# Strassen's seven block products for eight in the up projections of the first token group

### What does this kernel compute?

```python
scores = scale * q @ k^T ; attn = (scores * Dmat) @ v        # B=4, H=8, S=576, D=64
x = attn reshaped to [2304, 512]
a = x @ w_a ; b = x @ w_b                                    # w_a, w_b: [512, 1536]
x = (a * b) @ w_out                                          # w_out: [1536, 512]
logits = x @ w_gate + modality_bias[modality_id] ; e = argmax
out[rows of e] = gate * (relu(x[rows of e] @ w1[e]) @ w2[e]) # E=8, w1: [512, 1024]
```

### Which lines change?

For the first group, the 512 inputs are cut in two halves of two chunks, the 768 tokens in two halves, and [w_a | w_b] in two columns. The resulting 2x2 by 2x2 block product (eight block products of 6 matmuls each) is computed by the Strassen-Winograd scheme from seven (P1 to P7). POOL makes three sums of weight blocks (plus one in place) for every block of 128 hidden columns, 256 elements a partition each, and four sums of blocks of x once, 768 elements a partition each. ACT and DVE split those sums too: the seven blocks of x are split inside the retention passes, after passes 2 to 12; the low parts that each pass made of its own x remain for the third group alone. ACT copies three partial results a step from PSUM, DVE does four additions and two multiplications a step. The down product of the block before is done in two runs of nine matmuls, between P5 and P7 and between P3 and P4. The rows of the second group are stored as plain fp32 and split during the first group's steps. The gate weights in all partitions (`wg_all`) are loaded after the first group's last down product, where before it was at the group's start. The second and third group otherwise work as before, with the weight splits of a and b in one instruction of 1024 elements for two of 512.

```diff
+PRODUCTS = 7
+X_SLOT = 4 * 2 * (KD // 2) * HALF
+X11, X21, X22, T1, T2, T3, T4 = range(PRODUCTS)
+P1, P6, P5, P7, P3, P4, P2 = range(PRODUCTS)
+WEIGHT_OF = (0, 5, 4, 6, 2, 3, 1)
+X_OF = (X11, T2, T1, T3, X22, T4, X21)
...
-    def first_product(pe, m):
-        pe.wait_ge(s_wh, 1)
-        pe.wait_ge(s_wl, 1)
-        made = [(w, part, t) for t in range(KD) for w, part in ((wh, 0), (wh, 1), (wl, 0))]
-        for n, (w, part, t) in enumerate(made):
-            last = pe.matmul(bank[m][:, 0:HALF], w[0][m][:, P * t:P * t + P], x[:, 0, part, t, 0:HALF],
-                             start=(n == 0), stop=(n == len(made) - 1))
-        last.then_inc(s_b if m else s_a, 1)
...
+    def weight_sums(pool, F, par, landed):
+        pool.wait_ge(s_raw[par], landed)
+        A11, A12, A21, A22, S1, S2, S3 = (raw_up[par][:, 2 * P * i:2 * P * i + 2 * P] for i in range(PRODUCTS))
+        pool.tensor_tensor(S3, A11, A21, ALU.subtract).then_inc(s_sum, 1)
+        pool.tensor_tensor(S1, A21, A22, ALU.add).then_inc(s_sum, 1)
+        pool.wait_ge(s_sum, 4 * F + 1)
+        pool.tensor_tensor(S2, A22, S3, ALU.subtract).then_inc(s_sum, 1)
+        pool.wait_ge(s_sum, 4 * F + 3)
+        pool.tensor_tensor(A21, A12, S2, ALU.subtract).then_inc(s_sum, 1)
...
+    def high_raw(act, F, par, landed):
+        act.wait_ge(s_raw[par], landed)
+        act.activation(wh_up[par][:, 0:512], raw_up[par][:, 0:512], ACT.Copy).then_inc(s_wh1, 1)
+    def high_sums(act, F, par):
+        act.wait_ge(s_sum, 4 * F + 4)
+        act.activation(wh_up[par][:, 512:], raw_up[par][:, 512:], ACT.Copy).then_inc(s_wh, 1)
+    def low_raw(dve, F, par):
+        dve.wait_ge(s_wh1, F + 1)
+        dve.tensor_tensor(wl_up[par][:, 0:512], raw_up[par][:, 0:512], wh_up[par][:, 0:512].bitcast(F32), ALU.subtract)
+    def low_sums(dve, F, par):
+        dve.wait_ge(s_wh, F + 1)
+        dve.tensor_tensor(wl_up[par][:, 512:], raw_up[par][:, 512:], wh_up[par][:, 512:].bitcast(F32),
+                          ALU.subtract).then_inc(s_wl, 1)
...
+    def product(pe, par, n, ps, start, stop):
+        s, last = WEIGHT_OF[n], None
+        for c in range(KD // 2):
+            at = slice(2 * P * s + P * c, 2 * P * s + P * c + P)
+            for w, part in ((wh_up, 0), (wh_up, 1), (wl_up, 0)):
+                last = pe.matmul(ps[:, 0:HALF], w[par][:, at], xs[:, X_OF[n], part, c, :],
+                                 start=(start and last is None), stop=(stop and c == 1 and w is wl_up),
+                                 skip_group_check=True)
+        last.then_inc(s_p, 1)
...
+    def keep_p1(act, F, par, A):
+        act.wait_ge(s_p, PRODUCTS * F + 1)
+        act.activation(p1[par][:, :], A[:, 0:HALF], ACT.Copy).then_inc(s_c, 1)
+    def keep_p6(act, F, B):
+        act.wait_ge(s_p, PRODUCTS * F + 2)
+        act.activation(p6[:, :], B[:, 0:HALF], ACT.Copy).then_inc(s_c, 1)
+    def keep_v(act, F, A):
+        act.wait_ge(s_p, PRODUCTS * F + 3)
+        act.activation(v_sum[:, :], A[:, 0:HALF], ACT.Copy).then_inc(s_c, 1)
+    def add_c22(dve, F, B):
+        dve.wait_ge(s_p, PRODUCTS * F + 4)
+        dve.wait_ge(s_c, 3 * F + 3)
+        dve.tensor_tensor(v_sum[:, :], B[:, 0:HALF], v_sum[:, :], ALU.add).then_inc(s_d, 1)
...
+    SPLIT_HIGH = {2: (X11,), 4: (X21,), 8: (X22,), 9: (T3,), 10: (T1, T2), 11: (T4,)}
+    SPLIT_LOW = {3: (X11,), 5: (X21,), 9: (X22,), 10: (T3,), 11: (T1, T2), 12: (T4,)}
+    ORDER = [i for n in sorted(SPLIT_HIGH) for i in SPLIT_HIGH[n]]
+    COPIED = {X11: 2, X21: PAIRS, X22: 2 * PAIRS}
+    SUMMED = {T1: 1, T3: 2, T2: 3, T4: 4}
+    def block_high(act, i):
+        if i in COPIED:
+            act.wait_ge(s_xh, COPIED[i])
+        else:
+            act.wait_ge(s_t, SUMMED[i])
+        act.activation(xs[:, i, 0, :, :], blocks[i] if i in blocks else x_sums[i][:, :, :], ACT.Copy).then_inc(s_xsh, 1)
+    def block_low(dve, i):
+        dve.wait_ge(s_xsh, ORDER.index(i) + 1)
+        if i in (T1, T2):
+            dve.wait_ge(s_t, SUMMED[i] + 2 if i == T1 else SUMMED[T4])
+        dve.tensor_tensor(xs[:, i, 1, :, :], blocks[i] if i in blocks else x_sums[i][:, :, :],
+                          xs[:, i, 0, :, :].bitcast(F32), ALU.subtract).then_inc(s_xsl, 1)
+    def row_sums(pool, n):
+        (x11, x12), (x21, x22) = halves
+        if n == 12:
+            pool.wait_ge(s_xh, 2 * PAIRS - 2)
+            pool.tensor_tensor(x_sums[T1][:, :, :], x12, x11, ALU.subtract).then_inc(s_t, 1)
+            pool.wait_ge(s_xh, 2 * PAIRS)
+            pool.tensor_tensor(x_sums[T3][:, :, :], x22, x12, ALU.subtract).then_inc(s_t, 1)
+        if n == 13:
+            pool.wait_ge(s_t, 1)
+            pool.tensor_tensor(x_sums[T2][:, :, :], x22, x_sums[T1][:, :, :], ALU.subtract).then_inc(s_t, 1)
+            pool.wait_ge(s_t, 3)
+            pool.tensor_tensor(x_sums[T4][:, :, :], x21, x_sums[T2][:, :, :], ALU.subtract).then_inc(s_t, 1)
...
+            row_sums(pool, n)
...
+        for par in range(2):
+            strassen["weight_sums"](pool, par, par, 32)
...
             if n == ALL - 3:
-                first_high(act)
+                act.wait_ge(s_xsl, PRODUCTS)
+                strassen["high_raw"](act, 0, 0, 32)
+                strassen["high_sums"](act, 0, 0)
+                act.wait_ge(s_rawo[0], 16)
+                strassen["out_high"](act, 0)
+            if n == ALL - 2:
+                strassen["keep_p1"](act, 0, 0, bank[0])
+                strassen["keep_p6"](act, 0, bank[1])
+            if n == ALL - 1:
+                strassen["keep_v"](act, 0, bank[0])
             if n >= 0:
                 b, j = n // PAIRS, n % PAIRS
                 act.wait_ge(s_o, n + 1)
                 for g, rows, cols in pieces(b):
-                    last = act.activation(x[:, g, 0, j, rows], wide[:, cols], ACT.Copy)
+                    to = (x_first, x_second, x[2][0])[g]
+                    last = act.activation(to[:, j, rows], wide[:, cols], ACT.Copy)
                 last.then_inc(s_xh, 1)
+            for i in SPLIT_HIGH.get(n, ()):
+                block_high(act, i)
             if n == ALL - 2:
-                up_high(act, 1)
+                act.wait_ge(s_qd, ALL - EARLY)
+                act.wait_ge(s_kd, ALL)
+                strassen["high_raw"](act, 1, 1, 32)
+                strassen["high_sums"](act, 1, 1)
...
+            if n == ALL - 1:
+                strassen["add_c22"](dve, 0, bank[1])
+            if n >= LATE:
                 b, j = n // PAIRS, n % PAIRS
                 dve.wait_ge(s_xh, n + 1)
                 for g, rows, cols in pieces(b):
-                    last = dve.tensor_tensor(x[:, g, 1, j, rows], wide[:, cols], x[:, g, 0, j, rows].bitcast(F32),
-                                             ALU.subtract)
-                last.then_inc(s_xl, 1)
+                    if g == 2:
+                        dve.tensor_tensor(x[2][1][:, j, rows], wide[:, cols], x[2][0][:, j, rows].bitcast(F32),
+                                          ALU.subtract).then_inc(s_xl, 1)
+            for i in SPLIT_LOW.get(n, ()):
+                block_low(dve, i)
...
-                pe.wait_ge(s_xl, n)
+                pe.wait_ge(s_xh, n)
+            if n > LATE:
+                pe.wait_ge(s_xl, n - LATE)
...
-            if n >= ALL - 2:
-                first_product(pe, n - (ALL - 2))
+            if n == ALL - 2:
+                pe.wait_ge(s_wl, 1)
+                pe.wait_ge(s_xsl, PRODUCTS)
+                strassen["product"](pe, 0, P1, bank[0], True, False)
+                strassen["product"](pe, 0, P6, bank[1], True, False)
+            if n == ALL - 1:
+                pe.wait_ge(s_c, 1)
+                strassen["product"](pe, 0, P5, bank[0], False, False)
+                pe.wait_ge(s_c, 2)
+                strassen["product"](pe, 0, P7, bank[1], False, False)
...
+        def strassen_step(Fi, Fp, par, where, f):
+            if where == "first":
+                high_second(Fi, par)
+                return
+            A, B = (ps_a, ps_b) if par == 0 else (ps_b, ps_a)
+            opening = where == "second"
+            if not opening:
+                act.wait_ge(s_hid, 2 * Fi - 2)
+            strassen["keep_p1"](act, Fi, par, A)
+            high_first(Fi - 1, 1 - par)
+            if where != "last":
+                strassen["high_raw"](act, Fi + 1, 1 - par, 32 * (Fp + par + 1))
+            act.wait_ge(s_hl, 2 * Fi - 1)
+            strassen["keep_p6"](act, Fi, B)
+            if where != "last":
+                strassen["high_sums"](act, Fi + 1, 1 - par)
+            strassen["keep_v"](act, Fi, A)
+            if where == "last":
+                split_up(Fi + 1, Fp + par, 1 - par, True)
+            split_down(Fi, Fp, par)
+            if where == "middle" and par == 0:
+                second_rows(f // 2 - 1)
+            high_second(Fi, par)
...
+        for F in range(2, FB):
+            strassen["weight_sums"](pool, F, F % 2, 32 * (F // 2 + 1))
+        pool.wait_ge(s_x1l, KD)
         for i in range(TILES):
```

(148 more changed lines are left out.)

239 lines of the change are left out of this document (138 added, 101 removed).

### Where does the old version spend its time?

The page is one execution under the profiler, slowest core; times in us unless marked ns, Lnnn a source line. Parts: engine busy times, 40 slices in busy tenths (PEclk is TensorE's granted clock), DMA queues, the critical chain, the costliest instruction groups (busy, mean ns, idle before and its releaser), DMA issues.

```text
span 777.3 us, 14656 instructions
## 1 busy us (share of the span) xinstructions
PE 767.8 (99%) x4983; PEld 704.4 (91%) x4985; DVE 428.3 (55%) x925; ACT 224.8 (29%) x427; POOL 86.5 (11%) x122
## 2 busy tenths in 40 slices
PE   9999999999999999999999999999999999999996
PEld 6888999999999999999999999999989898998984
DVE  3566644233333488888467888886773532444221
ACT  2333323223233323322234223234102421422111
POOL 3553000000000000000002000000022122130211
PEclk9999999999999999999999999999999999999999
DMA  9998241221212121212453221231215332150000
GB/s 208 233 226 175 69 150 46 77 65 57 81 42 79 43 82 40 81 44 77 136 177 96 67 71 50 81 144 61 83 58 174 136 109 95 42 188 13 29 27 16
DMA packets 102094, 72.45 MB, mean 93 GB/s; under 512 B 46366, under 2 KB 87710, under 8 KB 101920
## 3 DMA queue, kind: packets, MB, share of 16 engines
q1 hardware_dynamic: 82928, 51.77, 24.8%
q0 software_dynamic: 4544, 16.33, 6.2%
q10 hardware_dynamic: 14576, 3.74, 2.8%
HBM read 63.14 MB, written 9.74 MB: 94 GB/s over the span
## 4 chain that ended last, share of the span: by engine, by line
PE 94%; SPq 3%; DMA 1%; issue 1%; DVE 0%; ACT 0%; POOL 0%; DVEq 0%; ACTq 0%; POOLq 0%
PE wide L1420 37%; PE bank L1439 19%; PE bank L2101 14%; PE bank L265 13%; PE bank L748 2%; PE wide L813 2%; SPq L510 1%; PE wide L780 1%; PE bank L803 1%; DMA v_nat<-in_v_dram 1%; PE wide L313 1%; PE bank L713 1%; PE wide L1451 1%; PE bank L718 1%; SPq L526 1%
## 5 line engine op out<-in xcount | busy, mean ns | idle before, releaser
L1420 PE MATMUL wide<-x,wh 128*128 128x384 f32 x1120 | 284.9, 335 | 0.2 <-DVE hid L1145 0.2
L1420 PEld LDWEIGHTS wide<-x,wh 128*128 128x128 f32 x1120 | 203.2, 188 | 3.7 <-DVE hid L1145 0.6
L1420 PE MATMUL wide<-x,wl 128*128 128x384 f32 x560 | 187.6, 335 | 0.0
L1420 PEld LDWEIGHTS wide<-x,wl 128*128 128x128 f32 x560 | 105.1, 188 | 0.0
L1020 ACT ACTIVATE hh<-hid 128x384 fp32r<-128x384 f32 x72 | 37.8, 526 | 189.5 <-DVE hid L1145 189.5
L1145 DVE TENSOR_TENSOR hid<-wide,a_sb 128x384 f32<-128x384 f32 x70 | 39.3, 561 | 96.8 <-PE wide L1420 82.3
L1439 PE MATMUL bank<-wh,hl 128*128 128x512 f32 x216 | 84.8, 393 | 0.0
L1439 PE MATMUL bank<-wl,hh 128*128 128x512 f32 x216 | 84.7, 392 | 0.0
L1439 PE MATMUL bank<-wh,hh 128*128 128x512 f32 x216 | 84.6, 391 | 0.0
L265 PE MATMUL bank<-xTh,expert_whl 128*128 128x384 f32 x320 | 82.1, 334 | 0.0
L2101 PE MATMUL bank<-expert_whl,hTh 128*128 128x512 f32 (+1 forms) x256 | 79.8, 392 | 0.0
(11 more groups left out here) (302 smaller groups left out, 946.2 us busy)
## 6 DMA issues: line engine op xcount, KB each, us to landing
expert_raw<-in_moe_w_dram SPq DMA_DIRECT2D x12, 1024.0 KB, 5.3
raw<-in_moe_w_a_dram SPq DMA_DIRECT2D x36, 256.0 KB, 3.3
raw<-in_moe_w_b_dram SPq DMA_DIRECT2D x36, 256.0 KB, 3.8
raw<-in_moe_w_out_dram SPq DMA_DIRECT2D x36, 256.0 KB, 2.7
q_nat<-in_q_dram SPq DMA_DIRECT2D x16, 256.0 KB, 6.0
k_nat<-in_k_dram SPq DMA_DIRECT2D x29, 128.0 KB, 5.5
x_rows<-x POOLq DMA_DIRECT2D x2, 1548.0 KB, 7.6
v_nat<-in_v_dram ACTq DMA_DIRECT2D x22, 128.0 KB, 5.4
```

The source lines that it names most:

```text
L1420: last = pe.matmul(ps[:, 0:HALF], w[par][m][:, P * t:P * t + P], x[:, g, part, t, cols], start=(k0 == 0), stop=(k0 == 3 * KD - 1))
```

### How long did it take before?

| what | value |
|---|---|
| time, median of 3 runs | 778.68 us (778.3 to 780.35) |
| span of the profiled execution | 777.3 us |
| PE busy | 767.8 us, 99% of the span |
| DVE busy | 428.3 us, 55% |
| ACT busy | 224.8 us, 29% |
| POOL busy | 86.5 us, 11% |
| PE share of the chain that ended last | 94% |
| granted PE clock | 9 tenths or more in all 40 slices |
| retention passes and first products | about 24 to 94 us of the span |
| first group's later steps | about 94 to 248 us |

### What happened to the run time?

New time over old: 1.0296, so slower.

| kernel | median us | range | runs |
|---|---|---|---|
| before | 779.39 | 778.3 to 780.35 | 4 |
| changed | 801.91 | 801.52 to 803.14 | 4 |

The ratio of changed to before is 1.0296 (95% interval 1.0281 to 1.0311): 22.5 us slower, where 7 us faster was forecast and 776.5 us was the upper end of the range. The profiled execution's span is 799.7 us (777.3 before).

The account below looks back on a forecast made before the run. PE was taken to bound the kernel where the change acts. From 778.7 us, 12.5 off in the steps, 4.7 added in retention and 0.5 for joints gave 771.4; the prediction was 771.5 us, range 767.5 to 776.5.

Parts of the forecast that it names:

- A step was to be 1.04 us shorter: First group's 12 steps: PE makes 42 matmuls for 48, taking off 1.04 us each, 12.5 us in all.
- In the steps no wait was expected: First group's steps: ACT's copies and DVE's additions, 0.75 to 0.8 us with signals, fit inside a block product of 1.04 us.
- the joints at the first group's start and end: Start and end of the first group: an allowance of 0.5 us lost there.
- In the retention passes PE was to wait 4.7 us for ACT: Retention passes: seven ACT copies splitting x, 0.8 us each, less 0.15 us slack in six passes, cost PE 4.7 us.
- The named way to the other side: First group's steps: DVE's addition freeing P1's bank comes over 1 us late each step, about 784 us; chance of slower 0.08.
- the sum itself, 778.7 - 12.5 + 4.7 + 0.5: Whole kernel: starting time less the steps' gain, plus the retention waits and the joints, giving 771.4 us.

### Why was the prediction wrong?

The main cause of the measured outcome is where DVE's code came to lie. The change left DVE's program ten instructions shorter in front of the experts' loop over the units, and in its new place the loop waited for code 2.2 to 6.3 us at a time. With nothing but 24 idle semaphore increments put ahead, which move that code back past the old place, the changed kernel took 778.0 us for 801.9. The kernel before, with all its eight products but with each block's two splits of w_a and w_b on DVE merged to one instruction, took 803.3 us for 778.8, and with the increments 779.5. So about 24 us of the outcome have nothing to do with the seven products.

The difference of the two profiled spans, 22.4 us, adds up so; the last three rows, 24.0 us, belong to the code waits:

| where | us |
|---|---|
| first group: 11.49 us a step for 12.46, from its first products on | -11.1 |
| retention passes: PE waits for ACT's tail copy, six times | +4.0 |
| first group's second step: PE waits behind DVE's setup | +2.3 |
| remainder up to the second group's start | +0.2 |
| second group: 4.24 us for 24 products, 4.18 before | +1.4 |
| one stretch of 3.4 us at 1.2 GHz for 2.4, at 548 us (16 matmuls in 4.45 us, 2.88 before) | +1.6 |
| code wait of 6.3 us in the experts' second unit, mostly hidden by products under way | +0.7 |
| code waits at the last units, up to the last store: PE waits 2.8 us and then works 3.4 us at 1.2 GHz | +4.5 |
| from the last store to the end: 23.2 us, 4.4 before | +18.8 |

Point by point:

- A step was to be 1.04 us shorter, since PE bounds it and makes 42 matmuls for 48. Right in mechanism, and nearly in size: 0.97 us, 11.1 us of 12.5 in the whole group. In the fastest version (770.9 us, with the increments and both pieces of work moved as told below), making one product twice brought a step from 11.49 to 12.53 us. The 0.07 us that are missing came with cutting a step's products and down products into more runs; that was seen, not tested.
- In the steps no wait was expected, though narrowly, with DVE busy for 8 to 9 us of each. Right for all steps but the second one; DVE is busy 9.0 of 11.5 us in a middle step.
- 0.5 us was put down for the joints at the first group's start and end. Too small: the second step alone lost 2.3 us, and its cause was not among the terms. The setup of the routing tables, eight small DVE instructions over 2.1 us, had been free in the kernel before, where PE waited for nobody there. In the changed kernel it takes 3.9 us, most of it beside POOL's new sums, and stands before the addition that ACT and then PE wait for. With it moved to the second group the kernel took 775.7 us for 778.0.
- In the retention passes PE was to wait 4.7 us for ACT. Right: 4.0 us in six waits, and the copy of 768 elements took 0.85 us for an estimate of 0.8. With the copies moved to where ACT is idle in the next pass the time fell by 3.3 us, to 774.75.
- The named way to the other side, DVE's addition coming over 1 us late in every step, for 784 us, did not happen. The loss came by a way that the forecast did not name.
- The step that failed is the sum itself, 778.7 - 12.5 + 4.7 + 0.5. It took everything outside the touched stretches as unchanged. The place of each engine's code was not one of its terms, and the experts, the last quarter of the span, got no chance at all of changing; there the code waits cost 24 us.
- The range of 767.5 to 776.5 us was too narrow for the rest as well: even with the code back in a good place, 778.0 us lies 1.5 us above it and 6.6 us above the sum. The steps gave 1.4 us less than forecast, the second step took 1.8 us more than the joints' 0.5, the second group 1.4 us, the retention passes 0.5 us less. About 1.6 us more is an estimate from the clock: in the ten timed runs of that kernel, the two with a mean granted clock of 0.997 took 776.2 and 777.1 us, the eight with 0.995 or 0.996 took 777.6 to 778.6 us, so that most seem to have a stretch at 1.2 GHz such as the one at 548 us. Nearly 1 us stays open.

On the mechanism. The waits sit between branches of the loop, one or two code packets move in each, and their number (58 to 60 for 18 to 20 over the whole kernel) goes with the loss in each kernel that has it. In the turns that have no unit left, DVE executes only the loop's head, a branch about halfway and the loop's end; each is followed by such a wait. Moving the loop by 256 instructions left the time as it was, 801.7 us, with the same 15 waits at the same branches; moving it by 24 or 170 removed the waits, and by 208 brought them back, in part at other branches. The Trainium skill, on its page "Runtime: NRT & Kernel Launch" under "Instruction fetch mechanics", says that code is held in two blocks of 16 KiB or 256 instructions, and that a taken branch to a block that is not held must wait for it. The runs agree with the 256. They do not agree with a reach of 369 instructions, the loop's length in the built program: by that the kernel with 170 increments should have had the waits, and its leftover turns took 1.1 us. An estimate from the runs: modulo 256 the loop's head was at 248, 32 and 40 in the slow kernels and at 50, 56, 64 and 210 in the others, so a block begins between 40 and 50. A head at 210 is then 160 to 169 behind that beginning and the loop still fits two blocks, one at 248 is 198 to 207 behind it and the loop does not, so that 306 to 352 of the 369 instructions count. Why not all of them was not found out.

What stays open: why the second group's matmuls are 3 to 4 ns longer (moving the low parts of its x by 32 bytes left them at 338 ns), and what brings the short stretches of lower clock, which the kernel before did not have in its profile. Of the ten profiled kernels with seven products nine have one, all but that with the 24 increments alone; of the three with eight products none has one before its last unit.

### What carries over to other kernels?

A change that adds or removes a few instructions ahead of a long loop with conditions can move the time by 3% with no arithmetic changed: when time appears in a stage that the diff does not touch, look for "issue" between branches in the chain, for packets on the code queues, and for time behind the last store, and move the code by a few idle instructions before judging the change. Then judge it: here the seven products were worth 1 us a step all along, and 8 us of the whole once two pieces of work, DVE's table setup and ACT's copies of x, had been taken off the way to PE. Small work on a helper engine that was free before (setup, splits) has to be placed again when the work around it gets new deadlines.

### What did the runs show of the hardware that was not expected?

- Code waits of DVE, mostly of 2.2 to 3.9 us, up to 6.3 us at once, at the branches of a loop of 369 instructions that lay at a bad place; a turn of the loop without work took 9.3 us for 1.15 us. In such turns waits with two code packets of 8 KB inside took 3.0 to 3.4 us, with one 2.2 us.
- The dependence on place comes back after 256 instructions. With 0 instructions ahead the changed kernel was slow (801.9 us), with 24 good (778.0), with 208 slow (806.4), with 256 slow (801.7) with the waits of 0.
- Four small DVE instructions of 0.18 to 0.31 us took 0.60 to 0.73 us beside POOL's sums of 256 elements a partition, and 0.18 to 0.31 us again where POOL made no sums.
- Idle work at the wrong place is dear: 170 semaphore increments at DVE's start left PE busy only 8.0 of 18 us there, PE's granted clock was 0.72 over that stretch, and the run ended 13 us later than that with 24.
- Nine of ten profiles with seven products have a stretch of 3.4 us at 1.2 GHz for 2.4 ahead of the last unit. In six it lies at 542 to 554 us, in the changed kernel at 548 us, behind the transposes and small products at the last group's end, and PE had been busy without a break for over 100 us; there 16 matmuls took 4.45 us for 2.88. In four it lies at the end of the 2.1 to 2.4 us that PE waits at the first group's second step, or up to 1.6 us behind (one profile has both).
